# Gated convolution and Fourier-mixed MLP behind a decayed attention: ScalarE's first steps in another order, the first batch's first taps on ScalarE, `x` split by 128 features, and two `down` products at the borders of token groups

**Profile.** One profiled execution on the slowest core, in us unless ns is written; L12 is line 12 of the kernel. 1 busy time (PEld: TensorE's weight loads), 2 busy tenths in 40 slices (PEclk: granted clock), 3 DMA queues, 4 the chain that ended last, 5 costly groups with the idle time before them and its releaser, 6 DMA issues.

```text
span 577.5 us, 13430 instructions
## 1 busy us (share of the span) xinstructions
PE 556.3 (96%) x5623; PEld 530.0 (92%) x5623; DVE 387.9 (67%) x858; ACT 211.8 (37%) x482; POOL 16.2 (3%) x35
## 2 busy tenths in 40 slices
PE   5999999999999999999999999999999999999995
PEld 4887998899999998998999999999999999999995
DVE  7798888978848686877847476886935474552221
ACT  5354364534352135335252134335334134322210
POOL 0001000000000000000000000000000000000000
PEclk9699999999999999999999999999999999999999
DMA  7668301232302000222202001132000000000000
GB/s 254 190 217 294 99 14 44 72 93 63 92 30 57 29 15 28 75 59 86 59 28 59 28 1 42 32 89 87 15 1 28 28 0 2 1 1 28 27 1 27
DMA packets 16234, 34.60 MB, mean 60 GB/s; under 512 B 3312, under 2 KB 6640, under 8 KB 15920
## 3 DMA queue, kind: packets, MB, share of 16 engines
q1 hardware_dynamic: 13632, 27.20, 15.8%
q0 software_dynamic: 2112, 6.29, 3.1%
q10 hardware_dynamic: 432, 0.27, 0.1%
HBM read 29.03 MB, written 4.72 MB: 58 GB/s over the span
## 4 chain that ended last, share of the span: by engine, by line
PE 84%; DVE 7%; ACT 4%; issue 2%; DMA 1%; DVEq 0%; POOL 0%; ACTq 0%
PE bank L933 41%; PE bank L1018 23%; PE evens L960 3%; PE bank L1003 3%; PE bank L998 2%; PE bank L1046 2%; PE sums L969 2%; PE bank L1117 2%; PE sums L980 1%; PE bank L1083 1%; PE bank L1127 1%; PE bank L1052 1%; DVE w_lo L867 1%; DMA oddr_raw<-in_odd_row_dram 1%; DVE unT_lo L690 1%
## 5 line engine op out<-in xcount | busy, mean ns | idle before, releaser
L915 DVE SCALAR_TENSOR_TENSOR h_lo<-bank,h_hi 128x256 fp32r<-128x256 f32 x144 | 60.5, 422 | 106.6 <-ACT h_hi L683 102.1
L933 PE MATMUL bank<-unT_hi,w_hi 128*128 128x256 f32 x432 | 125.1, 290 | 4.5 <-DVE unT_lo L690 2.4
L933 PE MATMUL bank<-unT_lo,w_hi 128*128 128x256 f32 x432 | 122.0, 283 | 0.0
L933 PE MATMUL bank<-unT_hi,w_lo 128*128 128x256 f32 x432 | 121.6, 281 | 0.0
L683 ACT ACTIVATE h_hi<-bank 128x256 fp32r<-128x256 f32 x144 | 54.7, 381 | 164.0 <-PE bank L933 164.0
L1018 PE MATMUL bank<-w_hi,h_hi 128*128 128x384 f32 x288 | 99.9, 347 | 0.0
L1018 PE MATMUL bank<-w_lo,h_hi 128*128 128x384 f32 x288 | 97.6, 339 | 0.0
L1018 PE MATMUL bank<-w_hi,h_lo 128*128 128x384 f32 x288 | 97.3, 338 | 0.0
L933 PEld LDWEIGHTS bank<-unT_hi,w_hi 128*128 128x128 f32 x432 | 81.2, 188 | 9.6 <-DVE unT_lo L690 5.0
L933 PEld LDWEIGHTS bank<-unT_hi,w_lo 128*128 128x128 f32 x432 | 81.6, 189 | 0.0
L933 PEld LDWEIGHTS bank<-unT_lo,w_hi 128*128 128x128 f32 x432 | 81.5, 189 | 0.0
(11 more groups left out here) (185 smaller groups left out, 1043.4 us busy)
## 6 DMA issues: line engine op xcount, KB each, us to landing
v_in<-in_v_dram SPq DMA_DIRECT2D x24, 224.0 KB, 2.7
w_raw<-in_w_dram SPq DMA_DIRECT2D x2, 2304.0 KB, 10.5
out_dram<-u POOLq DMA_DIRECT2D x24, 192.0 KB, 2.3
a_in<-in_alpha_dram SPq DMA_DIRECT2D x44, 96.9 KB, 2.2
q_in<-in_q_dram SPq DMA_DIRECT2D x44, 96.0 KB, 2.2
k_in<-in_k_dram SPq DMA_DIRECT2D x44, 96.0 KB, 2.3
dftd<-in_dft_d_dram SPq DMA_DIRECT2D x1, 582.0 KB, 4.4
wval_raw<-in_w_val_dram SPq DMA_DIRECT2D x1, 576.0 KB, 5.5
```

The source lines that it names most:

```text
L915: dve.scalar_tensor_tensor(h_lo[:, f % HBUF, :], ps[:, 0:GW], 0.0, h_hi[:, f % HBUF, :].bitcast(F32), ALU.max, ALU.subtract).then_inc(s_re ...
L933: last = pe.matmul(ps, l, r, start=(i == 0), stop=(i == len(mms) - 1))
```

**Starting point.**

| what | value |
|---|---|
| time, median of 3 runs | 577.25 us (576.12 to 578.04) |
| the profiled execution | 579.33 us, span 577.5 us |
| TensorE busy | 556.3 us (96%) |
| VectorE busy | 387.9 us (67%) |
| ScalarE busy | 211.8 us (37%) |
| granted TensorE clock, mean of the span | 0.99 of full speed |
| TensorE in 40 slices | 5999999999999999999999999999999999999995 |
| granted clock in 40 slices | 9699999999999999999999999999999999999999 |

**Reference program.**

```python
# q, k, v: (4, 8, 768, 48), alpha the same, all f32
for t in range(S):                       # decayed linear attention
    state = alpha[:, :, t, :, None] * state + einsum('bhd,bhe->bhde', k[:, :, t], v[:, :, t])
    y[:, :, t] = einsum('bhd,bhde->bhe', q[:, :, t], state)
x = y.transpose(0, 2, 1, 3).reshape(4, 768, 384)
gate_pre = sum(conv_w[j] * xp[:, j:j + S, :] for j in range(5))    # xp: x with 4 zero rows ahead
x = (sigmoid(gate_pre) * (x @ w_val)) @ w_out                      # w_val, w_out: 384 x 384
mixed = real(fft(fft(x, axis=1), axis=2))
u = x + mixed
un = (u - mean(u)) / sqrt(var(u) + 1e-6)
out = u + maximum(un @ w_ch1, 0) @ w_ch2                           # 384 x 1536, 1536 x 384
```

**Modification.** ScalarE's `diag` step (the negated identity and 15 diagonal matrices) waits for the table of taps alone; the four copies of the "odd" tables become a step of their own behind chunk 0. Their loads have a semaphore apart from that of the taps. Four matmuls without use ("idle") stand behind chunk 0's `y`. `tapj` of a chunk follows that chunk's step instead of the next one's. The first tap of each VectorE set of the first batch goes to ScalarE ("tapa"). The high and low parts of `x` and the first tap of later batches are made per 128 features, in slots one after another. At a border of groups the first transpose stands ahead of `down` NF-3 and the second ahead of `down` NF-2, so two `down` products follow it. In `front()` the next batch's first `scores` and `kt` move ahead of `v`, and `comb` ahead of the last `zsum`; in FIRST the statistics move from slots 3, 17 to 5, 19 and two weight splits by one slot.

```diff
+def x_parts(kind, half):
+    return [(kind, 0, half, m) for m in range(K)]
+TAP_SETS = ((K - 1, 0, HALF), (K - 1, HALF, HALF + 2 * CH), (1, HALF, S), (K - 1, HALF + 2 * CH, S))
+EARLY = {2: [("tapa", 0, 0, 0)], 4: [("tapa", 0, 1, 0)], 5: [("tapa", 0, 2, 0)]}
+LATE = {0: [("tapj", 0, 0, 0), ("odd", 0, 0, 0)], 1: [("tapj", 0, 1, 0)], 2: [("tapj", 0, 2, 0), ("whi", 0, 0, 0), *x_parts("xhi", 0)],
+        3: [("wd", 0, 0, 0), ("tapj", 0, 3, 0), ("wdl", 0, 0, 0)] + [("tapv", 0, 0, t) for t in range(1, 3)],
...
+        5: [("tapv", 0, 1, t) for t in range(1, TAPS)] + [*x_parts("xhi", 1), ("tapa", 0, 3, 0)]
+            + [("wd", 0, 2, 0), ("tapj", 0, 5, 0), ("wdl", 0, 2, 0)] + [("tapv", 0, 2, 1), *x_parts("xlo", 1)]
+            + [("tapv", 0, 2, t) for t in range(2, TAPS)] + [("whi", 0, 1, 0)] + [("tapv", 0, 3, t) for t in range(1, TAPS)]}
 def prologue():
...
-        sch += attention(0, c, "sum", "y", "state")
+        sch += attention(0, c, "sum", "y", "state") + EARLY.get(c, [])
+        if c == 0:
+            sch += [("idle", 0, 0, 4)]
...
-        if c > 0:
-            sch += [("tapj", 0, c - 1, 0)]
...
+        sch += LATE.get(c, [])
 def front(b):
...
-    sch = [("val", b, 0, 0)] + [("tapj", 0, NCH - 1, 0) for _ in range(1) if b == 0]
+    sch = [("val", b, 0, 0)]
...
+    if 0 < b < B - 1:
+        sch += attention(n, 0, "scores", "kt")
     sch += [("v", b, m, 0) for m in range(K)] + [("foldlo", b, 3, 0)]
...
-    if 0 < b < B - 1:
-        sch += attention(n, 0, "scores", "kt")
...
-    return sch + [("t", b, 0, 0), ("t", b, 1, 0), ("zsum", b, 2, 0), ("comb", b, 0, 0)]
+    return sch + [("t", b, 0, 0), ("t", b, 1, 0), ("comb", b, 0, 0), ("zsum", b, 2, 0)]
-FIRST = {"pair": (0, 13), "stat": (3, 17), ...
+FIRST = {"pair": (0, 13), "stat": (5, 19), ...
-         "wlo": ((1, 1, "w1"), (2, 1, "w2"), (5, 2, "w1"), (6, 2, "w2")), ...
+         "wlo": ((1, 1, "w1"), (2, 1, "w2"), (6, 2, "w1"), (7, 2, "w2")), ...
 def mlp(b):
...
-            slots[s] += [("tap0", n, half, 0)]
-            slots[s + 1] += [("xhi", n, half, 0), ("xlo", n, half, 0)]
+            for m in range(K):
+                slots[s + m] += [("tap0", n, half, m)]
+                slots[s + m + 1] += [("xhi", n, half, m), ("xlo", n, half, m)]
...
             sch.append(("h", b, g, f))
             sch += early
+            if f == NF - 1 and g < NG - 1:
+                sch.append(("t", b, (g + 1) * TG, 0))
             if f >= 2:
                 sch.append(("down", b, g, f - 2))
             sch += [st for st in steps if st not in early]
         if g < NG - 1:
-            sch += [("t", b, (g + 1) * TG, 0), ("down", b, g, NF - 2), ("t", b, (g + 1) * TG + 1, 0)]
-        else:
-            sch.append(("down", b, g, NF - 2))
+            sch.append(("t", b, (g + 1) * TG + 1, 0))
+        sch.append(("down", b, g, NF - 2))
         sch.append(("down", b, g, NF - 1))
 ScalarE:
                 if kind == "diag":
                     act.activation(neg[:, :], ident[:, :], ACT.Copy, scale=-1.0)
-                    act.wait_ge(s_small, 48)
+                    act.wait_ge(s_wconv, 16)
+                    for m in range(K):
+                        for t in range(TAPS):
+                            last = act.activation(diag[:, m, t, :], ident[:, :], ACT.Copy, scale=wconv[:, m, t:t + 1])
+                    last.then_inc(s_diag, 1)
+                elif kind == "odd":
+                    act.wait_ge(s_small, 32)
                     act.activation(oddc[:, :], oddc_raw[:, :], ACT.Copy)
                     act.activation(oddr[:, :], oddr_raw[:, :], ACT.Copy)
                     act.activation(first_hi[:, :], oddr_raw[:, 0:NC], ACT.Copy, scale=0.0)
                     act.activation(first_lo[:, :], oddr_raw[:, 0:NC], ACT.Copy, scale=0.0)
-                    for m in range(K):
-                        for t in range(TAPS):
-                            last = act.activation(diag[:, m, t, :], ident[:, :], ACT.Copy, scale=wconv[:, m, t:t + 1])
-                    last.then_inc(s_diag, 1)
+                elif kind == "tapa":
+                    m, first, end = TAP_SETS[a]
+                    act.wait_ge(s_xc, end // CH)
+                    act.activation(gate[:, m, first:end], xT[:, m, first:end], ACT.Copy,
+                                   scale=wconv[:, m, 0:1]).then_inc(s_tapa, 1)
 VectorE:
                 elif kind == "tapv":
-                    if f == 0:
-                        dve.wait_ge(s_xc, end // CH)
-                        dve.wait_ge(s_small, 48)
-                        dve.tensor_scalar(acc, xT[:, m, first:end], wconv[:, m, 0:1], None, ALU.mult).then_inc(s_tapv, 1)
+                    if f == 1:
+                        dve.wait_ge(s_tapa, a + 1)
 TensorE:
+                elif kind == "idle":
+                    for _ in range(f):
+                        pe.matmul(bank[0][:, 0:128], ident[:, :], ident[:, :], start=True, stop=True)
```

More of the change, by code:

```diff
@@ L39, in attention @@
     return [(kind, b, c, 0) for kind in kinds if not (kind in ("sum", "state", "kt") and c == NCH - 1)]
+def x_parts(kind, half):
+    return [(kind, 0, half, m) for m in range(K)]
+TAP_SETS = ((K - 1, 0, HALF), (K - 1, HALF, HALF + 2 * CH), (1, HALF, S), (K - 1, HALF + 2 * CH, S))
+GATES = ((K - 1, 0, 1), (1, 1, 3), (K - 1, 1, 4))
+TAP_BLOCKS = (K - 1, 1)
+EARLY = {2: [("tapa", 0, 0, 0)], 4: [("tapa", 0, 1, 0)], 5: [("tapa", 0, 2, 0)]}
+LATE = {0: [("tapj", 0, 0, 0), ("odd", 0, 0, 0)], 1: [("tapj", 0, 1, 0)], 2: [("tapj", 0, 2, 0), ("whi", 0, 0, 0), *x_parts("xhi", 0)],
+        3: [("wd", 0, 0, 0), ("tapj", 0, 3, 0), ("wdl", 0, 0, 0)] + [("tapv", 0, 0, t) for t in range(1, 3)],
+        4: [("wd", 0, 1, 0), ("tapj", 0, 4, 0), ("wdl", 0, 1, 0), ("wlo", 0, 0, 0)] + [("tapv", 0, 0, t) for t in range(3, TAPS)] + [("sig", 0, 0, 0), *x_parts("xlo", 0)],
+        5: [("tapv", 0, 1, t) for t in range(1, TAPS)] + [*x_parts("xhi", 1), ("tapa", 0, 3, 0)]
+            + [("wd", 0, 2, 0), ("tapj", 0, 5, 0), ("wdl", 0, 2, 0)] + [("tapv", 0, 2, 1), *x_parts("xlo", 1)]
+            + [("tapv", 0, 2, t) for t in range(2, TAPS)] + [("whi", 0, 1, 0)] + [("tapv", 0, 3, t) for t in range(1, TAPS)]}
 def prologue():
@@ L45, in prologue @@
     for c in range(NCH):
-        if c == 3:
-            sch += [("whi", 0, 0, 0), ("xhi", 0, 0, 0)]
         sch += attention(0, c, "mask")
-        if c == NCH - 1:
-            sch += [("xlo", 0, 0, 0)]
         if c + 1 < NCH:
             sch += attention(0, c + 1, "inv", "scale")
-        sch += attention(0, c, "sum", "y", "state")
+        sch += attention(0, c, "sum", "y", "state") + EARLY.get(c, [])
+        if c == 0:
+            sch += [("idle", 0, 0, 4)]
         if c + 1 < NCH:
@@ L57, in prologue @@
             sch += attention(0, c + 2, "load")
[L58 to L61, removed]
         if c + 1 < NCH:
             sch += attention(0, c + 1, "kt")
-        if c > 0:
-            sch += [("tapj", 0, c - 1, 0)]
[L66 to L84, removed]
+        sch += LATE.get(c, [])
+    return sch
 def front(b):
     n = b + 1
-    sch = [("val", b, 0, 0)] + [("tapj", 0, NCH - 1, 0) for _ in range(1) if b == 0]
+    sch = [("val", b, 0, 0)]
     sch += [("val", b, 0, 1), ("fold", b, 0, 0), ("foldhi", b, 0, 0)]
@@ L122, in front @@
         sch += attention(n, 0, "scale")
-    return sch + [("t", b, 0, 0), ("t", b, 1, 0), ("zsum", b, 2, 0), ("comb", b, 0, 0)]
-FIRST = {"pair": (0, 13), "stat": (3, 17), "scores": (1, 7, 10, 14, 18, 22), "y": (7, 10, 14, 18, 22, 25),
+    return sch + [("t", b, 0, 0), ("t", b, 1, 0), ("comb", b, 0, 0), ("zsum", b, 2, 0)]
+FIRST = {"pair": (0, 13), "stat": (5, 19), "scores": (1, 7, 10, 14, 18, 22), "y": (7, 10, 14, 18, 22, 25),
          "load": (None, 3, 7, 10, 14, 18, 26), "inv": (None, 4, 8, 11, 15, 19, 28), "scale": (None, 5, 9, 12, 16, 20, 30),
-         "wlo": ((1, 1, "w1"), (2, 1, "w2"), (5, 2, "w1"), (6, 2, "w2")), "x": (15, 26), "gate": (25, 36),
+         "wlo": ((1, 1, "w1"), (2, 1, "w2"), (6, 2, "w1"), (7, 2, "w2")), "x": (15, 26), "gate": (25, 36),
          "taps": ((16, 16, 17, 17, 19, 19, 20, 20, 21, 21, 23, 24), (29, 29, 31, 31, 32, 32, 33, 33, 34, 34, 35, 35))}
@@ L401, in tap_blocks @@
         def tap_blocks(c):
-            return K - 1 if c < NCH // 2 else 1
+            return TAP_BLOCKS[c >= NCH // 2]
         def updates(n):
@@ L415, in build @@
         s_dload = sem("dft_loaded")
-        s_small = sem("small_loaded")
+        s_small = sem("odd_tables_loaded")
+        s_wconv = sem("taps_loaded")
         s_diag = sem("diagonals_ready")
@@ L444, in build @@
         s_tap0 = sem("first_tap_ready")
+        s_tapa = sem("first_batch_first_tap_ready")
         s_tapv = sem("first_batch_taps_added")
@@ L548, in _ @@
         def _(act):
-            act.dma_start(wconv[:, :, :], conv_wt).then_inc(s_small, 16)
+            act.dma_start(wconv[:, :, :], conv_wt).then_inc(s_wconv, 16)
             act.dma_start(oddc_raw[:, :], odd_col).then_inc(s_small, 16)
@@ L605, in _ @@
```

(43 more changed lines are left out.)

**Estimate beforehand.** The prediction took TensorE, at 96% of the span, as the bound. From 577.25 us it took 6 (start), 2.2 (borders) and 0.5 (split of x) to reach 568.5 us, range 565 to 573.

**Effect.** The kernel now needs 2.3% less time.

The changed kernel takes 564.67 us (median, 564.07 to 565.19), the kernel before, on the same chip, 577.64 us (576.12 to 579.11). The ratio is 0.9772, with a 95% interval of 0.9751 to 0.9793: 13.0 us faster, where 8.75 us were forecast and 565.0 us was the lower end of the range.

The account below looks back on a forecast made before the run.

Parts of the forecast that it names:

- the path of the start: First 24 us: diagonals end near 8.7 us, key copy near 9.9, VectorE's `qd` of chunk 1 at 13.4.
- the 4.1 us of idle time: Start: TensorE stands for ScalarE's key copy, which puts it on half clock; without the gap chunk 1 gains another 3.4 us.
- 6 us in all: Start: 3.1 us from earlier chunk 1 scores and 3.4 us from the clock, counted together as 6 us.
- the borders, "about 0.3 us" each: Eight group borders: next `h` waits about 0.3 us for the transposes' low part; a second `down` covers it, 2.2 us.
- x's split, "0.5 us": Split of `x` frees ScalarE and VectorE sooner for `h`: 0.5 us of the 2.0 us of `h_lo` waits.
- The rival: Borders: second transpose waits for previous slot's bank, over 1 us each; VectorE and loads keep early gain; near 580 us; slower 0.02.

Follow-up runs that it names:

- x in one slot: Changed kernel with the nine steps of a half of x in one slot and the next, still as three instructions each: 565.34 us.
- x whole: Changed kernel with high and low part of a half of x, in the three later batches, as one instruction each in one slot: 566.84 us.

**Why the prediction had the side right and the size wrong.**

**The main cause of the measured outcome.** The gain of 13.0 us is the sum of five parts, in each of which TensorE stood or ran slowly before. The largest is at the eight borders between token groups: the two transposes there were moved one `down` product earlier, which gave 4.1 us by the traces (8 times 0.51), and the kernel took 568.7 us with that part alone put back. The start of the program has 3.4 us, which is what the other four parts leave of the 13.0; with ScalarE's copies of the odd tables alone put back ahead of its diagonals, the kernel lost 2.7 of them. The order of steps in the front, between the store of one batch and the MLP of the next, has 2.3 us. The first batch's statistics two slots later, with two weight splits one slot later, have 2.2 us. The split of x's high and low parts in three has 1.1 us. The four parts that were undone alone and read behind the first product make 9.7 us by the traces, where the pair of before and after has 9.6 us there, so they add up. No single part is more than a third of the gain. At the borders it was TensorE's own order that left too little work behind the second transpose. In the start, the first batch's statistics and x's split, ScalarE or VectorE stood or worked, in its own fixed order, ahead of something that TensorE needed; for the front the waits are of that kind too, but which step holds them was not followed. The Trainium skill (TensorE: Matmul & The Clock Gate, section "Architectural detail: the array is 16× 32×32, not 1× 128×128") calls the queues of ScalarE and VectorE strictly first in, first out; the trace agrees: ScalarE stood for 4.9 us in front of a square root, and for the last 1.1 us of that the `h` behind it was ready.

**Right: the path of the start.** It was said that the diagonals would end near 8.7 us and the key copy follow near 9.9 us. They ended at 8.4 and it began at 9.84 us. It was said that VectorE's `qd` of chunk 1 would end at 13.4 us, and it did (13.36). It was also said that chunk 1 would take 3.8 us instead of 7.27 between its scores and chunk 2's. It took 5.9 us, but 2.2 us of that are tap matmuls that the forecast did not name and that stood in chunk 2 before; without them it is 3.7.

**Wrong: that without the 4.1 us of idle time TensorE would keep its clock, with chunk 0's products near 10.5 us and chunk 1's scores at 13.4 us, 6 us in all.** The long gap, TensorE's wait for ScalarE's copy of the keys, went, and the granted clock fell to half (1.2 GHz) all the same, at 10.7 us, when TensorE had stood for 0.9 us. It came back at 14.2 us. Chunk 0's products started at 11.13 us, held for 1.3 us by the load of `v`; the second of them still took 1.71 us, and the four filling matmuls, to which the forecast gave no time of their own, another 1.32 us. So chunk 1's scores started at 15.03 us instead of 16.50: 1.5 us and not 3.1. In five more traces with the same first steps the clock fell at 8.1 to 9.1 us and came back at 15.2 to 18.3 us; there no load held the products, and they started at 11.5 to 12.4 us. The start gave 5.5 us in the pair of traces: 1.5 us by then, 3.6 us in chunk 1, and 0.4 us of a wait for `gate` that is gone. That this is near the 6 us is luck, as typically it is 3.4 us. With the odd tables alone put back ahead of the diagonals the kernel took 567.4 us, 2.7 us more than the changed one; with ScalarE's new order alone in the kernel before it took 576.0 us against 577.6. The first taps on ScalarE and the earlier place of the tap matmuls were not undone alone, so their share of the 3.4 us stays open.

**Wrong by half, and the first reason for the miss: the borders, "about 0.3 us" each, 2.2 us.** They cost 0.51 us each, 4.1 us. The 0.3 us is the idle time of the matmul row. One such matmul lasts 0.28 us and the next starts 0.12 us behind it, so the last one before a wait still counts as busy while nothing new enters. By their starts, the last `down` row and the second `h` row behind one border lay 0.81 us apart with the wait and 0.30 us without it: 0.51 us. The row of the weight loads had 0.6 us for the same wait. The Trainium skill says (TensorE: Matmul & The Clock Gate, section "Step-by-step: what each phase is for") that the drain of one matmul overlaps the fill of the next; by that rule a gap between rows is shorter than the pause in issue, and the trace agrees: 0.3 against 0.6 us.

**Wrong, and the second reason: what was not priced at all.** The prediction had nothing for the front's order and nothing for the first batch's slots. With the front put back the kernel took 567.05 us, and its trace lost 0.95, 0.97 and 0.35 us in three batches. With the slots put back it took 566.1 us, and its trace lost 1.8 and 0.3 us in the first batch. By the traces that is 4.4 us, more than the whole miss of 4.2. The trace of before showed it: a wait of 1.07 us on `h_lo` at 101.58 us, and ScalarE idle for 4.9 us just before. The prediction named part of the 2.0 us of waits on `h_lo` as a matter of x. More than half of them is this one wait, in a place where x has no step.

**Wrong in part: x's split, "0.5 us".** The split in three instructions gave 1.1 us, through the state update and not through `h_lo`; the spreading over slots gave nothing (565.3 us with all in one slot).

**The rival did not occur.** The second transpose waited for no bank: of the nine waits for the transposes' low part one of 0.2 us is left, ahead of the first batch's first `h`. VectorE kept nothing of the early gain either: TensorE has no matmul idle time between 20 and 50 us, with VectorE 95% busy there. The load of `v` kept some in the profiled execution, the 1.3 us above.

Term by term, then, the start was counted at 6 us and gave 3.4, the borders at 2.2 and gave 4.1, x at 0.5 and gave 1.1, and two parts at nothing and gave 4.4. The start, counted too high, hid 2.6 us of what the other terms lacked.

The lower end of the range was too tight as well: the terms of the borders and of x were taken from sums of matmul idle time, and at the borders such a sum showed about half of the cost.

**What to carry to other kernels.**

Price a wait of TensorE from the idle time of its weight loads, or from the time between two fixed events around it, not from the gap between matmul rows, which hid about half of a short stop here. Look for the instruction at which a helper engine stands idle in front of a ready one that TensorE needs, and move the waiting one a slot or two later: here the statistics, with a square root of two columns in them, and two weight splits, moved so, gave 1.8 us ahead of the first store. Before a reordering is counted as cosmetic, look up in the trace what stood behind each moved step.

**What the runs showed that I had not expected.**

The clock at the start differs between executions of one program. It was at half from 13.0 to 23.2 us before, from 10.7 to 14.2 us in the changed kernel, from 9.1 to 15.9 us with x in one slot (the same prologue), from 8.1 to 18.3 us with x whole (the same again), and never in the one execution of ScalarE's new order alone. Nine runs of that last kernel lie between 574.67 us at a mean clock of 0.998 and 577.64 us at 0.987. Since the stretches behind the first store repeat, that spread of about 3 us is put down to the start, and a single pair of traces may show 5.5 us where the medians allow 3.4. What tips the clock in one execution and not in the other stays open. The loads' landing differs too: VectorE did not wait for the first `k` in the changed kernel's execution, 0.25 us with x in one slot and 0.55 us with x whole, and the first scores started at 8.05, 8.29 and 8.47 us.
